# Both slices of a step in one block, scores two tiles ahead, outputs in the keys' bank and scaled one step later

**Profile.** One profiled execution on the slowest core, in us unless ns is written; L12 is line 12 of the kernel. 1 busy time (PEld: TensorE's weight loads), 2 busy tenths in 40 slices (PEclk: granted clock), 3 DMA queues, 4 the chain that ended last, 5 costly groups with the idle time before them and its releaser, 6 DMA issues.

```text
span 1245.2 us, 25164 instructions
## 1 busy us (share of the span) xinstructions
PE 1208.7 (97%) x8475; PEld 1072.1 (86%) x8475; DVE 779.9 (63%) x2314; ACT 540.9 (43%) x1289; POOL 626.5 (50%) x579
## 2 busy tenths in 40 slices
PE   6999999999999999999999999999999999999998
PEld 5777787888878898898998998998998998998997
DVE  5888989889898446876653553553553553553553
ACT  4776867777677444322322322422412412412420
POOL 4998757667676438616416416426326326326310
PEclk9999999999999999999999999999999999999999
DMA  4774747645455471112012012011011012022002
GB/s 135 256 272 146 285 160 241 218 117 213 175 188 209 185 289 56 36 46 69 17 52 68 11 57 67 7 60 67 3 64 67 1 66 67 0 67 67 0 0 76
DMA packets 72942, 130.25 MB, mean 105 GB/s; under 512 B 42016, under 2 KB 42016, under 8 KB 63648
## 3 DMA queue, kind: packets, MB, share of 16 engines
q1 hardware_dynamic: 72864, 129.27, 29.9%
HBM read 110.12 MB, written 19.14 MB: 104 GB/s over the span
## 4 chain that ended last, share of the span: by engine, by line
PE 78%; POOL 8%; DVE 6%; issue 5%; ACT 3%; DMA 0%; SPq 0%; ACTq 0%; DVEq 0%; POOLq 0%
PE banks L485 24%; PE banks L487 23%; PE banks L486 23%; POOL probs L1393 2%; PE banks L521 2%; PE banks L554 2%; PE banks L530 1%; POOL lower L1406 1%; POOL lower L1400 1%; POOL g_lo L1351 1%; POOL wd_lo L1356 1%; DVE upper_left L1034 1%; PE banks L547 1%; POOL wu_lo L1356 1%; ACT probs L790 1%
## 5 line engine op out<-in xcount | busy, mean ns | idle before, releaser
L1366 POOL TENSOR_TENSOR w_lo<-wu_raw,w_hi 128x512 fp32r<-128x512 f32 x64 | 83.2, 1311 | 383.0 <-ACT w_hi L885 383.0
L485 PE MATMUL banks<-xo_lo,w_hi 128*128 128x288 f32 x896 | 266.1, 297 | 2.3 <-DVE parts_f L1194 2.2
L486 PE MATMUL banks<-xo_hi,w_lo 128*128 128x288 f32 x896 | 264.4, 295 | 0.0
L487 PE MATMUL banks<-xo_hi,w_hi 128*128 128x288 f32 x896 | 263.5, 294 | 0.0
L1275 DVE SCALAR_TENSOR_TENSOR x<-banks,plan_e,x 128x512 f32<-128x512 f32 x126 | 94.6, 751 | 239.2 <-PE banks L487 237.9
L485 PE MATMUL banks<-wd_lo,h_hi 128*128 128x512 f32 x576 | 224.8, 390 | 0.0
L487 PE MATMUL banks<-wd_hi,h_hi 128*128 128x512 f32 x576 | 224.5, 390 | 0.0
L486 PE MATMUL banks<-wd_hi,h_lo 128*128 128x512 f32 x576 | 224.4, 390 | 0.0
L1194 DVE TENSOR_TENSOR parts_f<-banks,parts_f 128x288 f32<-128x288 f32 x320 | 145.2, 455 | 72.4 <-PE banks L487 70.0
L952 ACT ACTIVATE h_hi<-parts_f 128x288 fp32r<-128x288 f32 x192 | 84.9, 445 | 237.6 <-DVE parts_f L1194 237.4
L485 PEld LDWEIGHTS banks<-xo_lo,w_hi 128*128 128x128 f32 x896 | 167.9, 187 | 5.0 <-DVE parts_f L1194 2.7
(11 more groups left out here) (128 smaller groups left out, 2453.9 us busy)
## 6 DMA issues: line engine op xcount, KB each, us to landing
wu_raw<-in_moe_w_dram SPq DMA_DIRECT2D x32, 512.0 KB, 4.4
wd_raw<-in_moe_w_dram SPq DMA_DIRECT2D x32, 512.0 KB, 4.0
wu_hi<-kept_up_hi SPq DMA_DIRECT2D x14, 1024.0 KB, 5.5
wu_lo<-kept_up_lo SPq DMA_DIRECT2D x14, 1024.0 KB, 8.9
wd_hi<-kept_down_hi SPq DMA_DIRECT2D x14, 1024.0 KB, 6.3
wd_lo<-kept_down_lo SPq DMA_DIRECT2D x14, 1024.0 KB, 8.6
q_nat<-in_q_dram SPq DMA_DIRECT2D x64, 72.0 KB, 2.2
wu_raw<-in_moe_w_in_dram SPq DMA_DIRECT2D x8, 512.0 KB, 4.9
```

Source lines behind the costliest of these rows:

```text
L485: pe.matmul(to, a_hi, b_lo, start=first, stop=False, skip_group_check=added)
L486: pe.matmul(to, a_lo, b_hi, start=False, stop=False, skip_group_check=added)
L487: return pe.matmul(to, a_hi, b_hi, start=False, stop=last, skip_group_check=added)
L1366: pool.tensor_tensor(w1_lo[:, i], w1_operand(i), w1_hi[:, i].bitcast(F32), ALU.subtract).then_inc(lo_split["up"], 1)
```

**Starting point.**

| what | value |
|---|---|
| median of three runs | 1249.07 us (1247.74 to 1250.44) |
| the profiled execution's own time | 1247.27 us |
| its span in the trace | 1245.2 us |
| TensorE busy | 1208.7 us, 97% |
| VectorE busy | 779.9 us, 63% |
| ScalarE busy | 540.9 us, 43% |
| GpSimd busy | 626.5 us, 50% |

**Reference program.**

```python
# attention: (2, 8, 576, 64); only the 32 largest scores of a row are kept
scores = scale * np.matmul(q, k.transpose(0, 1, 3, 2))
kth = np.partition(scores, -32, axis=-1)[..., -32:-31]
scores = np.where(scores >= kth, scores, -1e9)
attn = np.exp(scores - np.max(scores, axis=-1, keepdims=True))
attn = attn / (np.sum(attn, axis=-1, keepdims=True) + 1e-09)
x = np.matmul(attn, v)                       # then as (1152, 512)
# first layer: w_in (512, 2048), w_out (2048, 512)
h = x @ w_in
x = (h / (1 + np.exp(-h))) @ w_out
# second layer: 8 experts, w1 (512, 1024), w2 (1024, 512) each
P = np.exp(x @ w_gate - (x @ w_gate).max())
for _ in range(8):
    P /= P.sum(1, keepdims=True) + 1e-09
    P /= P.sum(0, keepdims=True) + 1e-09
    P *= N / E
out = sum(P[:, e:e+1] * (np.maximum(x @ w1[e], 0) @ w2[e]) for e in range(8))
```

**Change tried.** In TensorE's step the transposes of a new head come first, then both slices, the filler products in one piece, the weighing of the values, the spreading of the sums, the transposes of the probabilities, and last the scores of the tile two steps ahead. The outputs are written into the free columns of the bank that the keys' transposes use, and are copied (ScalarE) and scaled (VectorE) one step later. VectorE writes the inverse sums already repeated along the free dimension, so that one transpose spreads them where two to four products did. The queries have two buffers. For the first 18 tiles VectorE takes the minimum of the halves itself, where GpSimd made it in two passes; ScalarE's order in a step is rearranged.

```diff
--- before.py
+++ after.py
@@ -268,7 +268,7 @@
         kT = sb("kT", [P, H, KHALF], F32, early)
         qT = sb("qT", [P, QSLOTS, QT], F32, early)
         k_nat = sb("k_nat", [KROWS, 2, QC, 2, D], F32, early)
-        q_nat = sb("q_nat", [QROWS, QC, 2, D], F32, early)
+        q_nat = [sb("q_nat_0", [QROWS, QC, 2, D], F32, early)]
         v_nat = sb("v_nat", [P, H, KC, D], F32, early)
         scores = sb("scores", [P, 3, S], F32, early)
         upper = sb("upper", [P, 2, KHALF], F32, early)
@@ -282,6 +282,8 @@
         xt_lo = sb("xt_lo", [P, KD, QT], F32R, early)
         g_f32 = sb("g_f32", [P, GSLOTS, QT], F32, early)
         lower = sb("lower", [P, 2, KHALF], F32, early)
+        q_nat.append(sb("q_nat_1", [QROWS, QC, 2, D], F32, early))
+        inverse = sb("inverse", [P, 2, 2, D], F32, early)
         early.close()
 
         w1_hi = sb("w1_hi", [P, PRODUCTS, 2, HF], F32R)
@@ -306,7 +308,7 @@
         ps_up, ps_down, ps_gate = banks[:, 0:4], banks[:, 4:7], banks[:, 7, :]
         ps_logits = ps_gate[:, 0:GROUPED * LT // P].rearrange("p (i j x) -> p j i x", j=N // LT, x=REST)[:, :, :, 0:E]
         ps_sums = ps_gate[:, LT:LT + E]
-        XO, RO = P, QT
+        RO = QT
 
         idented, made = sem("idented"), sem("made")
         qkv_in = [sem("qkv_in_even"), sem("qkv_in_odd")]
@@ -403,9 +405,8 @@
                     need(sp, o_done, units_of_group(qr - 1, h // GROUP))
                     sp.dma_start(v_nat[:, h, 0:KF, :], v_h[b, h]).then_inc(arrived, 16)
                     sp.dma_start(v_nat[0:KTAIL, h, KF, :], v[b, h, KF * P:S, :]).then_inc(arrived, 16)
-                need(sp, heads_t, hh)
                 for c in range(2):
-                    sp.dma_start(q_nat[:, :, c, :], q_h[b, h, z]).then_inc(arrived, 16)
+                    sp.dma_start(q_nat[h % 2][:, :, c, :], q_h[b, h, z]).then_inc(arrived, 16)
 
             def load_half(stream, n, source, half):
 
@@ -499,7 +500,7 @@
                                      ident[0:KROWS, 0:KROWS])
                 for c in range(QC):
                     last = pe.transpose(ps_kq[:, 1, QROWS * c:QROWS * (c + 1)],
-                                        q_nat[:, c, :, :].rearrange("p c d -> p (c d)"),
+                                        q_nat[h % 2][:, c, :, :].rearrange("p c d -> p (c d)"),
                                         ident[0:QROWS, 0:QROWS])
                 last.then_inc(heads_t, 1)
 
@@ -525,7 +526,6 @@
             def transpose_probs(tile):
                 pe.wait_ge(exp_done, tile + 1)
                 need(pe, pT_copied, tile)
-                need(pe, o_copied, units_by(tile - 1))
                 for c in range(KC):
                     last = pe.transpose(ps_t[:, c // 4, P * (c % 4):P * (c % 4 + 1)],
                                         probs[:, tile % 2, P * c:P * (c + 1)], ident[:, :])
@@ -539,19 +539,20 @@
                 h, r = TILES[tile % NT]
                 pe.wait_ge(pT_copied, tile + 1)
                 need(pe, o_copied, unit)
+                pe.wait_ge(kq_ready, heads_by(tile + 5))
                 if r == REST_TILE:
                     for pp in range(2):
                         for c in range(KC):
                             for j in range(2):
                                 i = 2 * pp + j
-                                last = pe.matmul(ps_t[D * j:D * (j + 1), 1, XO + REST * pp:XO + REST * (pp + 1)],
+                                last = pe.matmul(ps_kq[D * j:D * (j + 1), 0, RO + REST * pp:RO + REST * (pp + 1)],
                                                  v_nat[0:keys_in(c), GROUP * h + i, c, :],
                                                  pT[0:keys_in(c), tile % 2, c, REST * i:REST * (i + 1)],
                                                  start=(c == 0), stop=(c == KC - 1))
                 else:
                     for c in range(KC):
                         for j in range(2):
-                            last = pe.matmul(ps_t[D * j:D * (j + 1), 1, XO:XO + P],
+                            last = pe.matmul(ps_kq[D * j:D * (j + 1), 0, RO:RO + P],
                                              v_nat[0:keys_in(c), h - 1 + j, c, :],
                                              pT[0:keys_in(c), (tile - 1 + j) % 2, c, :],
                                              start=(c == 0), stop=(c == KC - 1))
@@ -564,20 +565,9 @@
                     return
                 pe.wait_ge(rinv_ready, tile + 1)
                 need(pe, x_scaled, unit)
-                pe.wait_ge(kq_ready, heads_by(tile + 4))
-                if TILES[tile % NT][1] == REST_TILE:
-                    for pp in range(2):
-                        for j in range(2):
-                            i = 2 * pp + j
-                            last = pe.matmul(ps_kq[D * j:D * (j + 1), 1, RO + REST * pp:RO + REST * (pp + 1)],
-                                             stats[:, tile % 2, 35:36].to_broadcast([P, D]),
-                                             ident[:, REST * i:REST * (i + 1)], start=True, stop=True)
-                else:
-                    for j in range(2):
-                        last = pe.matmul(ps_kq[D * j:D * (j + 1), 1, RO:RO + P],
-                                         stats[:, (tile - 1 + j) % 2, 35:36].to_broadcast([P, D]), ident[:, :],
-                                         start=True, stop=True)
-                last.then_inc(r_done, 1)
+                pe.wait_ge(kq_ready, heads_by(tile + 5))
+                pe.transpose(ps_kq[:, 1, RO:RO + P], inverse[:, unit % 2, :, :].rearrange("p j d -> p (j d)"),
+                             ident[:, :]).then_inc(r_done, 1)
 
             def weights_there(stream, n):
 
@@ -655,22 +645,20 @@
             transpose_head(0, 0)
             transpose_head(1, 0)
             scores_of(0)
+            scores_of(1)
             for step in STEPS:
+                transpose_head(head_at(step + 2), units_by(step - 4))
                 silu_slice(slice_at(step, 0))
+                silu_slice(slice_at(step, 1))
                 if step < NT + FIRST_SLICE:
-                    keep_clock(ps_m[:, 1, 0:P], 4)
-                if step + 1 < ALL:
-                    scores_of(step + 1)
+                    keep_clock(ps_m[:, 1, 0:P], 10)
                 if 0 <= step - 3 < ALL:
                     weigh_values(step - 3)
-                if 0 <= step - 3 < ALL:
                     spread_sums(step - 3)
-                silu_slice(slice_at(step, 1))
-                if step < NT + FIRST_SLICE:
-                    keep_clock(ps_m[:, 1, 0:P], 6)
                 if 0 <= step - 2 < ALL:
                     transpose_probs(step - 2)
-                transpose_head(head_at(step + 2), units_by(step - 3))
+                if step + 2 < ALL:
+                    scores_of(step + 2)
 
 
             def column_sums(round_):
@@ -816,10 +804,10 @@
                 if r == REST_TILE:
                     need(act, xt_lo_done, KD * (tile // NT - 1) + 2 * h + 2)
                     act.copy(xt_f32[:, 2 * h:2 * h + 2, 2 * P:QT],
-                             ps_t[:, 1, XO:XO + 2 * REST].rearrange("p (c n) -> p c n", c=2)).then_inc(o_copied, 1)
+                             ps_kq[:, 0, RO:RO + 2 * REST].rearrange("p (c n) -> p c n", c=2)).then_inc(o_copied, 1)
                 else:
                     need(act, xt_lo_done, KD * (tile // NT - 1) + h // 2 + 1)
-                    act.copy(xt_f32[:, h // 2, P * r:P * (r + 1)], ps_t[:, 1, XO:XO + P]).then_inc(o_copied, 1)
+                    act.copy(xt_f32[:, h // 2, P * r:P * (r + 1)], ps_kq[:, 0, RO:RO + P]).then_inc(o_copied, 1)
 
             def split_output(qr, a):
 
@@ -897,29 +885,29 @@
             for step in STEPS:
                 if 0 <= step - 3 < ALL:
                     copy_pT(step - 3)
-                g_high(slice_at(step - 1, 0))
-                if step % NT == 3 and NT <= step < ALL + NT:
-                    split_output(step // NT - 1, 2)
-                take_slice(slice_at(step, 0))
                 if step + 1 < ALL:
                     copy_scores(step + 1)
+                if 0 <= step - 4 < ALL:
+                    copy_output(step - 4)
+                copy_kq(head_at(step + 2))
+                g_high(slice_at(step - 1, 0))
+                g_high(slice_at(step - 1, 1))
+                take_slice(slice_at(step, 0))
                 if 0 <= step - 2 < ALL:
                     exp_scores(step - 2)
                 if 0 <= step - 1 < ALL:
                     scale_max(step - 1)
-                g_high(slice_at(step - 1, 1))
-                if 0 <= step - 3 < ALL:
-                    copy_output(step - 3)
                 if 0 <= step - 2 < ALL:
                     guard_sum(step - 2)
+                if step % NT == 3 and NT <= step < ALL + NT:
+                    split_output(step // NT - 1, 2)
+                take_slice(slice_at(step, 1))
                 if step < ALL + 22:
                     split_pieces(pieces_at(step, 0))
                 if 0 <= step - 1 < ALL:
```

(30 more changed lines are left out.)

**Effect.** Change in run time: +5.9%.

The changed kernel takes 1323.46 us (median of four runs, 1320.6 to 1324.69) where the kernel before takes 1249.76 us in the same comparison: a ratio of 1.0592 (95% interval 1.0579 to 1.0605), 74 us slower. The profiled execution's span is 1321.8 us.

The account below looks back on a forecast made before the run. It took GpSimd's chain, then VectorE after the change, to bound the attention to 125 us, and TensorE from 125 to 430 us. Gains of 3, 4 and 5 us make 12 us, less 3 us for new waits: 1240 us, range 1230 to 1252.

Parts of the forecast that it names:

- 12 us of gains: Attention stage: 3 us in the first quarter, 4 us from spreading the sums, 5 us of TensorE's waits and slice switches.
- I give back 3 us for new waits: Allowance of 3 us for waits the change adds, taken off the 12 us gained, leaving 1240 us.
- the quarters' ends: Outputs scaled later are split later for the next quarter's first slice; TensorE could wait 2 us at each quarter.
- the scores behind the fold: Each scores product issues right behind the fold freeing its bank; TensorE could wait 0.3 us in some 55 steps.
- the strongest way to a slower kernel: Attention: later-scaled outputs and scores right behind the fold make TensorE wait, about 1256 us; chance of slower 0.18.
- VectorE as the limit at 5.3 us a step: About 20 to 125 us: VectorE replaces GpSimd's 5.46 us chain as limit; 0.2 us over 17 steps, 3 us gained.
- The spreading of the sums by one transpose: TensorE, 125 to 430 us: one transpose of some 0.27 us a unit, 8 us in all, saves 4 us.
- TensorE's waits and slice switches: TensorE, 125 to 430 us: idle before weighing values (3.7 us) and down slices (3.6 us) mostly goes; 5 us gained.

**Why the prediction was wrong.**

The main cause: the change puts ScalarE's copy of an output behind its copies of the probabilities and of the scores, and puts VectorE's scaling of that output early in VectorE's step, ahead of the search and the fold. VectorE, which had been busy nine tenths of the time here, then waited 79.0 us in the attention for those copies, against 4.1 us before. With nothing changed but that copy, moved to the front of ScalarE's step, the changed kernel took 1244.94 us instead of 1323.46 us, and the wait was 6.6 us.

The prediction was 1240 us, from 12 us of gains less 3 us. The step of it that failed is the term "I give back 3 us for new waits". The prediction saw that outputs are scaled a step later, but looked for the harm at the quarters' ends and at the scores behind the fold. It took the move of the scaling within VectorE's list as free. The size of this term was about 79 us, not 3, and it decided the result. The diff showed both moves; what was missing was to follow one output through them: weighed on TensorE, then behind two copies on ScalarE, one of which waits for GpSimd's 1.42 us, which itself waits for the end of VectorE's last search. That closes a loop from VectorE to VectorE, and it took 7.96 us from one tile's fold to the next in a step of the first quarter that scales an output, where a step had been 5.46 us.

The waits of TensorE that the profile after shows (21.8 us of the scores for the fold, 39.5 us of the transposes for the scaling, up to 620 us) are the same loop seen from its other side: with the copy moved they are 8.3 and 6.9 us. So the strongest way to a slower kernel that the prediction named, scores waiting for the fold, happens, but most of it as a result and not as the cause. (Its price of about 1256 us does not follow from its terms: 0.3 us in 55 steps and 2 us at each of three or four quarters, on top of 1237 us without new waits, make about 1260 us.)

The other points:

- First quarter, VectorE as the limit at 5.3 us a step, 3 us gained: wrong too, by less. The limit was named rightly: with the copy moved VectorE was busy 97.5 of 100 us there. But the reciprocal, now repeated over 64 or 128 columns, was called wider and put at nothing: 4.8 us and the pass of 0.46 us alone make the 5.3 us. It takes 0.53 or 0.94 us where it took 0.15 us, and with the copy moved the steps took 5.2 and 5.9 us in turn, no less than 5.46 us in the mean. Fold 19, the first of the second quarter, started at 105.73 us in the kernel before, at 107.99 us with the copy moved, and at 106.52 us when the reciprocal was one column as well. So taking two passes of 0.79 us each from GpSimd bought nothing there.
- The spreading of the sums by one transpose, 4 us saved from 125 to 430 us: right. In 130 to 420 us the two forms took 12.6 us, and with the copy moved the transposes take 9.2 us, so 3.4 us are saved.
- TensorE's waits and slice switches, 5 us: partly right. With the copy moved, the 3.7 us ahead of the weighing are gone. The down slices still wait 5.7 us for the low parts (3.6 us before), and 4.2 us are new, in the transposes of a new head, for the scaled outputs. The first pass of a slice's products takes 310 ns instead of 319 in the up slices, 309 instead of 317 in the down slices.

So the forecast of 12 us was too high in any case. With the wait undone the change is worth 3.6 us (1244.94 against 1248.58 us in the same comparison), and 8.3 us when only one column of each reciprocal is computed as well, in a kernel that does not scale its outputs rightly.

Part of the loss may be the clock's; no run shows how much. TensorE's granted clock was 0.90 from 300 to 420 us, where it had been 1.00, with TensorE busy 103 of 120 us instead of 115, and the second and third pass of a slice took 312 to 325 ns a product instead of 295. 1.00 is the 2.4 GHz level. After TensorE had stood idle for 1.76 us, waiting until 380.54 us for VectorE's scaling, the clock came down to 0.50, the 1.2 GHz level, where it stayed from 384 to 392 us. The Trainium skill ("TensorE: Matmul & The Clock Gate", section "What's actually happening") says that the throttled state is the default and that activity releases it. The trace agrees: the clock fell where TensorE waits, and was back at 1.00 from 300 to 420 us with the copy moved. VectorE's loop, not TensorE, set the step here, but a slower TensorE can lengthen this loop: the copy of the probabilities, which stands ahead of the output's copy, waited 23.6 us for TensorE's transposes, against 14.6 us with the output's copy moved.

**What to carry to other kernels.**

When a short operation moves to another place in an engine's list, ask what its input waits for at that moment, and what stands behind it in the list. A copy of 0.2 us cost 79 us because it stood behind two copies with waits of their own, and because its reader stood ahead of the longest work of the fullest engine; that the copy was enough is shown, while the reader's place was never changed alone. Draw the loop from that engine back to itself, add its durations, and compare with the step; take short copies that others wait for first.

**What the runs showed of the hardware.**

The reciprocal on VectorE is dear by the column. One column took 149 ns in the kernel before, 64 took 530 and 128 took 941 in the changed kernel: 6.4 ns for each column between 64 and 128, where a search for eight maxima over 288 columns took 452 ns, at most 1.6 ns a column. The Trainium skill ("VectorE: DVE Perf Modes", section "First, the fixed hardware budget") says that the reciprocal is an iterative division with a repeat count of 8. The rows agree that it is several times dearer than a pass; no run here tells the repeat count. In the wide form the input was one column read again and again; whether that counts was not tried.
